# Unread matmuls in TensorE's waits around the first mixture, and earlier hand-overs at its end

## What was changed

Four things are changed.

1. *Unread matmuls.* In `delta_rule`, `turns` of 3 and 7 stand in step 24 (behind `solve(Rp)` and behind `correct`), 2 in step 25 ahead of the routing product, 6 ahead of the last `rank` and 38 behind it. In `feed_forward` a new `turns` writes `hb[0]`: 8 behind the first matmul of totals, 52 between the two mixtures, behind the wait for the last `w_lo` pieces.
2. *Output by halves, ahead of a split.* The last quarter of `layer2` is sorted by half, with a semaphore of its own for `acc[0]`; `output` signals each half, POOL waits for each before its scatter. DVE does `output` ahead of `split_lo(e+1, 1-par, 1, 2)` instead of behind it.
3. *SP's registers.* `extra` stands ahead of the waits for the scatters.
4. *First rows by thirds.* The first layer 1 of tile 0 waits for each third `kd` of `xl` just ahead of the matmuls that read it.

```diff
+TURNS_ROUTED, TURNS_GATHERED, TURNS_BETWEEN = 38, 8, 52
@@ delta_rule, TensorE, in step i
                 first_turns(3)
+                if i > PAIRS:
+                    turns(2)
...
                 first_turns(4)
+                if i == PAIRS:
+                    turns(3)
                 if post:
                     correct()
...
                 first_turns(4)
+                if i == PAIRS:
+                    turns(7)
                 if post:
                     pe.wait_ge(e_low, i)
                     solve(Ep, dz_full, False)
...
             every_step(body)
+            turns(6)
             rank(BATCHES)
+            turns(TURNS_ROUTED)
@@ feed_forward, SP
+            n, b = extra(sp, E - 1)
             for par in range(2):
                 sp.wait_ge(scattered[par], 32 * (E // 2))
-            n, b = extra(sp, E - 1)
@@ feed_forward, POOL, scatter
-                pool.sem_inc(pool_moves, 1)
                 for a in range(2):
+                    pool.wait_ge(s[("out0_ready", "out_ready")[a]], n)
+                    pool.sem_inc(pool_moves, 1)
@@ feed_forward, DVE, output and step
-                dve.wait_ge(s["acc_full"], n + 1)
                 before()
                 for a in range(2):
-                    last = dve.scalar_tensor_tensor(
+                    dve.wait_ge(s[("acc0_full", "acc_full")[a]], n + 1)
+                    dve.scalar_tensor_tensor(
...
-                last.then_inc(s["out_ready"], 1)
+                        .then_inc(s[("out0_ready", "out_ready")[a]], 1)
...
                 rows_lo(first, 1 - par, e + 1)
-                split_lo(e + 1, 1 - par, 1, 2)
...
                 output(first, par, par, e, places)
+                split_lo(e + 1, 1 - par, 1, 2)
@@ feed_forward, TensorE
+                order = [(f, sub) for f in range(2 * fp, 2 * fp + 2) for sub in range(2)]
                 if fp == 3:
-                    last.then_inc(s["acc_full"], 1)
+                    order.sort(key=lambda of: of[1])
...
+                    if f == E - 1:
+                        last.then_inc(s[("acc0_full", "acc_full")[sub]], 1)
+            def turns(n, w, x):
+                for _ in range(n):
+                    pe.matmul(hb[0][:], w, x, start=True, stop=True)
+
+            turns(TURNS_GATHERED, w1_of(w_hi, 0)[:, 0, 0:P], w1_of(w_hi, 0)[:, 0, 0:512])
...
             for half in range(2):
                 pe.wait_ge(w_lo_ready[half], 3 * E)
+            turns(TURNS_BETWEEN, hh[:, 3, 0:P], hh[:, 3])
             pe.wait_ge(first["out_ready"], E)
...
-                if f == 0:
+                if f == 0 and not (isinstance(t, int) and t == 0):
                     pe.wait_ge(m_t_lo, 3 * (t + 1))
...
                 for kd in range(3):
+                    if f == 0 and isinstance(t, int) and t == 0:
+                        pe.wait_ge(m_t_lo, kd + 1)
```

More of the change, by code:

```diff
@@ L1026, in feed_forward @@
         w_lo_ready = [sem("w_lo_ready0"), sem("w_lo_ready1")]
-        names = ("t_full", "t_hi", "t_lo", "h_full", "h_hi", "h_lo", "acc_full", "out_ready")
+        names = ("t_full", "t_hi", "t_lo", "h_full", "h_hi", "h_lo", "acc_full", "out_ready", "acc0_full", "out0_ready")
         first = {k: sem(k) for k in names}
@@ L1148, in gather, with scatter @@
                                             oob_is_err=False).then_inc(gathered[which], 16)
-            def scatter(which, par, ids):
-                pool.sem_inc(pool_moves, 1)
+            def scatter(s, n, which, par, ids):
                 for a in range(2):
+                    pool.wait_ge(s[("out0_ready", "out_ready")[a]], n)
+                    pool.sem_inc(pool_moves, 1)
                     pool.indirect_dma_start(x2_rows, index(ids[:, a:a + 1]), rows_out[:, 2 * par + a], None,
@@ L1175, in step @@
                     split_lo(e + 1, 1 - par, c)
-                pool.wait_ge(first["out_ready"], e + 1)
-                scatter(par, par, scatter_ids[:, par])
+                scatter(first, e + 1, par, par, scatter_ids[:, par])
                 def one_more(k, n):
@@ L1185, in one_more @@
                     pool.wait_ge(scattered[par], 32 * (j + 1))
-                    pool.wait_ge(more["out_ready"], n + 1)
-                    scatter(2, par, more_ids)
+                    scatter(more, n + 1, 2, par, more_ids)
                 further(pool, e, one_more)
@@ L1319, in output @@
             def output(s, which, par, n, before):
-                dve.wait_ge(s["acc_full"], n + 1)
                 before()
                 for a in range(2):
-                    last = dve.scalar_tensor_tensor(
+                    dve.wait_ge(s[("acc0_full", "acc_full")[a]], n + 1)
+                    dve.scalar_tensor_tensor(
                         out=rows_out[:, 2 * par + a], in0=acc[a][:, 0:DM],
                         scalar=rows_in[:, par, a * ROW + DM:(a + 1) * ROW],
-                        in1=rows_in[:, par, a * ROW:a * ROW + DM], op0=ALU.mult, op1=ALU.add)
-                last.then_inc(s["out_ready"], 1)
+                        in1=rows_in[:, par, a * ROW:a * ROW + DM], op0=ALU.mult, op1=ALU.add)\
+                        .then_inc(s[("out0_ready", "out_ready")[a]], 1)
             rows_lo(first, 0, 0)
@@ L1422, in layer2 @@
                 pe.wait_ge(s["h_lo"], 4 * n + fp + 1)
-                for f in range(2 * fp, 2 * fp + 2):
-                    for sub in range(2):
-                        col = (f % 2) * BLOCK + sub * P
-                        for q, (a, b) in enumerate(PARTS):
-                            h, w = (hh, hl)[a], (w_hi, w_lo)[b]
-                            last = pe.matmul(acc[sub][:, 0:DM], h[:, fp, col:col + P], w2_of(w, par)[:, f],
-                                             start=(f == 0 and q == 0), stop=(f == E - 1 and q == 2))
-                if fp == 3:
-                    last.then_inc(s["acc_full"], 1)
+                order = [(f, sub) for f in range(2 * fp, 2 * fp + 2) for sub in range(2)]
+                if fp == 3:
+                    order.sort(key=lambda of: of[1])
+                for f, sub in order:
+                    col = (f % 2) * BLOCK + sub * P
+                    for q, (a, b) in enumerate(PARTS):
+                        h, w = (hh, hl)[a], (w_hi, w_lo)[b]
+                        last = pe.matmul(acc[sub][:, 0:DM], h[:, fp, col:col + P], w2_of(w, par)[:, f],
+                                         start=(f == 0 and q == 0), stop=(f == E - 1 and q == 2))
+                    if f == E - 1:
[4 more added lines that the diff above has]
+            turns(TURNS_GATHERED, w1_of(w_hi, 0)[:, 0, 0:P], w1_of(w_hi, 0)[:, 0, 0:512])
             transposes(first, 0, 0, 0, 1)
```

## The computation

```python
# 1: for each batch and head, position by position
y[:, :, t] = einsum('bhd,bhde->bhe', q[:, :, t], state)
v_old = einsum('bhde,bhd->bhe', state, kt)
state = state + bt * einsum('bhd,bhe->bhde', kt, vt - v_old)
# 2: first mixture, E = 8, D = 384, F = 1024; x is the 3072 x 384 result of 1
do_compute = x @ w_skip > 0
e_idx = argmax(xc @ w_gate, axis=1)          # gate_w: its softmax weight
y[mask] = gate_w[mask, None] * (maximum(xc[mask] @ w1[e], 0) @ w2[e])
out[do_compute] = xc + y
# 3: second mixture, one expert for all rows, 384 -> 2048 -> 384
h = maximum(x @ w_in, 0.0)
out = h * h @ w_out
```

## Where the time went without the edit

| | |
|---|---|
| median of three runs | 974.9 us |
| the profiled execution's own time | 973.0 us |
| its span | 971.0 us |
| mean granted TensorE clock | 0.974 |
| busy: TensorE, VectorE, ScalarE, GpSimd | 94%, 51%, 46%, 32% |

### Profiler output for the unedited kernel

How to read it: one execution, slowest core, us unless ns; L and a number is a source line. 1 busy time by engine, 2 the same in 40 slices (tenths; PEclk the granted TensorE clock), 3 DMA queues, 4 the chain that set the end, 5 groups by cost and what they waited for, 6 DMA issues and landing times.

```text
span 971.0 us, 27385 instructions
## 1 busy us (share of the span) xinstructions
PE 911.8 (94%) x11591; PEld 826.6 (85%) x11592; DVE 498.4 (51%) x994; ACT 444.8 (46%) x803; POOL 310.3 (32%) x305
## 2 busy tenths in 40 slices
PE   8999999999999982999999399999999999999998
PEld 4888888888888871999999289899999899898897
DVE  5666767777676653445545543333333333343332
ACT  5666666675666660455454333333333333332322
POOL 6456567666667653255454200000000000000000
PEclk9999999999999995899999599999999999999999
DMA  7333433644342211265655500010100200100200
GB/s 209 114 114 99 129 107 101 194 126 126 115 117 78 81 41 36 93 216 170 245 210 199 196 1 1 8 58 1 55 12 1 65 0 0 65 0 0 65 1 32
DMA packets 39223, 84.45 MB, mean 87 GB/s; under 512 B 9656, under 2 KB 29786, under 8 KB 36816
## 3 DMA queue, kind: packets, MB, share of 16 engines
q1 hardware_dynamic: 36176, 77.89, 25.3%
q0 software_dynamic: 2944, 5.05, 1.6%
HBM read 67.16 MB, written 17.42 MB: 87 GB/s over the span
## 4 chain that ended last, share of the span: by engine, by line
PE 82%; DVE 7%; DMA 5%; issue 2%; ACT 2%; POOL 1%; DVEq 0%; SPq 0%; POOLq 0%; ACTq 0%
PE h L1492 21%; PE acc L1508 21%; PE h L1416 5%; PE bX L806 4%; PE bX L823 3%; PE acc L1428 3%; DMA raw<-wts 3%; PE bU L827 3%; PE yb L896 3%; PE mb L880 3%; PE yb L889 3%; PE kb L917 3%; PE gB L846 2%; PE gA L846 2%; DVE X L657 2%
## 5 line engine op out<-in xcount | busy, mean ns | idle before, releaser
L1379 DVE SCALAR_TENSOR_TENSOR sqr<-h,relu 128x512 f32<-128x512 f32 x96 | 66.5, 692 | 186.9 <-ACT relu L1266 186.9
L1266 ACT ACTIVATE relu<-h 128x512 f32<-128x512 f32 x96 | 57.4, 598 | 195.0 <-PE h L1492 194.8
L1508 PE MATMUL acc<-w_hi,hl 128*128 128x384 f32 x384 | 129.8, 338 | 0.0
L1508 PE MATMUL acc<-w_hi,hh 128*128 128x384 f32 x384 | 129.6, 338 | 0.0
L1508 PE MATMUL acc<-w_lo,hh 128*128 128x384 f32 x384 | 129.1, 336 | 0.0
L657 DVE TENSOR_TENSOR X<-bX,cst 128x512 f16<-128x512 f32 x120 | 82.7, 689 | 89.3 <-PE bX L806 89.3
L1492 PE MATMUL h<-xh,w_hi 128*128 128x512 f32 x288 | 115.9, 402 | 1.4 <-DVE xl L1361 1.4
L1492 PE MATMUL h<-xh,w_lo 128*128 128x512 f32 x288 | 114.8, 398 | 0.0
L1492 PE MATMUL h<-xl,w_hi 128*128 128x512 f32 x288 | 114.6, 398 | 0.0
L1382 DVE TENSOR_TENSOR hl<-sqr,hh 128x512 fp32r<-128x512 f32 x96 | 66.5, 693 | 67.1 <-ACT hh L1268 67.1
L1268 ACT ACTIVATE hh<-sqr 128x512 fp32r<-128x512 f32 x96 | 60.7, 633 | 73.2 <-DVE sqr L1379 73.2
(11 more groups left out here) (161 smaller groups left out, 1938.4 us busy)
## 6 DMA issues: line engine op xcount, KB each, us to landing
raw<-wts SPq DMA_DIRECT2D x18, 1536.0 KB, 7.1
kq<-kqT SPq DMA_DIRECT2D x24, 448.0 KB, 4.0
R<-kv SPq DMA_DIRECT2D x24, 384.0 KB, 4.2
x_rows<-xs SPq DMA_DIRECT2D x48, 192.0 KB, 4.2
rows_in<-x_rows SPq DMA_DIRECT2D x8, 768.0 KB, 4.7
kn<-k_rows SPq DMA_DIRECT2D x24, 192.0 KB, 2.7
out<-rows_out SPq DMA_DIRECT2D x24, 192.0 KB, 1.9
raw_w<-first_w SPq DMA_DIRECT2D x24, 128.0 KB, 3.4
```

Source lines behind the costliest of these rows:

```text
L1266: act.activation(relu[:, f % 2], hb[f % 2][:], ACT.Relu).then_inc(m_relu, 1)
L1379: dve.scalar_tensor_tensor(out=sqr[:, f % 2], in0=hb[f % 2][:], scalar=0.0, in1=relu[:, f % 2], op0=ALU.max, op1=ALU.mult).then_inc(m_sqr, 1)
L1508: last = pe.matmul(acc[sub][:, 0:DM], h[:, f % 4, sub * P:(sub + 1) * P], w[1][:, f // 8].rearrange("p (f d) -> p f d", f=8)[:, f % 8], st ...
```

## Forecast, written ahead of the run

TensorE, busy for 94% of the span, was taken to bound the kernel. Gains and loss, 1.7 + 1.5 + 3.4 - 3.0 = 3.6 us, gave 969.4 (profiled) or 971.3 (median), middle 970.5 us, range 966 to 975.

## Timing with the edit

The edit saved 0.67% of the run time.

The changed kernel takes 971.5 us (median of 20 runs, 963.1 to 975.6), the kernel before took 974.75 in 20 runs beside it (971.8 to 985.0). The ratio is 0.9933, with a 95% interval of 0.9907 to 0.9958: some 0.7% faster, inside the 1% that was forecast. The profiled execution took 972.7 us with a span of 970.9, the same as before (971.0). So the first question is where a gain went that the profile of one execution does not show.

The account below looks back on a forecast made before the run.

Parts of the forecast that it names:

- the load's lateness being absorbed: Sign of a wrong prediction: the later load of half 1 in the first mixture's loop costs nothing, instead of 3 us.
- 1a, the delta rule's end: Unread matmuls keep full clock in the last delta-rule steps, shortening three matmul groups; gain 1.7 us.
- all on the path to the table write, the read-back and the gather: Claim at the delta rule's end that the whole 1.76 us saved there reaches the gather.
- 1b, the gathered rows: Unread matmuls fill the wait for gathered rows; the clock falls once more, gain 1.5 us out of 0 to 3.5.
- The rule of the Trainium skill: Clock halves only after a whole idle monitor stretch; at the gathered rows this would give the full 3.5 us.
- 1c, 4 and the clock: Between the mixtures, 52 unread matmuls and first rows by thirds let layer 1 start at full clock; gain 3.4 us.
- the rows land about 2 us earlier: Claim for the second mixture's rows: earlier outputs and SP registers land them near 547, about 2 us earlier.
- 2, the loop: In the first mixture's loop, output ahead of the split makes the load of half 1 later; loss 3 us.
- I take 0.8 in five steps less 1: How the loop's loss of 3 us was set, the load being on a chain with little slack.
- all of it comes: Rival: clock holds at both waits and earlier scatters pay for the late load; 9.6 us, 963.4 to 965.3, chance 0.25.
- The slower rivals: The late load decides, 976.3 to 978.2, chance 0.17; the unread matmuls don't hold the clock, 979 to 981, chance 0.05.

Follow-up runs that it names:

- experiment 10: The changed kernel with six unread matmuls at step 1, without three of the last four table writes (computation left out); 961.1 us, one run.
- experiment 1: The kernel before with only the unread matmuls of the change added; 973.2 us against 981.4, ratio 0.9946.
- experiment 3: The changed kernel with six unread matmuls around the first `solve(Rp)` of step 1 (the early fill); 964.3 us, ratio 0.9852.
- experiment 4: The changed kernel with more unread matmuls at the gathered rows: 50 instead of 38, 14 instead of 8, 5 behind the transposes; 968.5 us, ratio 0.9874.
- experiment 8: The changed kernel with both the six unread matmuls of experiment 3 and the larger fill at the gathered rows of experiment 4; 967.9 us, ratio 0.9885.
- experiment 7: The kernel of experiment 3 with the first store of gate weights 4.4 us earlier; 966.0 us, ratio 0.9867.
- experiment 6: The kernel of experiment 3 without the 52 unread matmuls between the mixtures; 967.1 us, ratio 0.9908.
- experiment 12: The kernel of experiment 3 without the thirds: the second mixture's first layer 1 waits for all of `xl`; 971.3 us, one run.
- experiment 5: The kernel of experiment 3 with the third low piece of half 1 split ahead of the outputs again; 968.4 us, ratio 0.9901, on another chip.
- experiment 11: The kernel of experiment 3 without the 38 unread matmuls behind the last `rank` and the eight behind the first totals; 975.7 us, ratio 0.9943.

## Afterwards

### Why the prediction was right, and where its steps were not

The forecast of 970.5 is 1 us from the median, but that closeness is luck. The sum was 3.6 us, and the stages of the profiles gained 7.4; the early fall, which was not in it, took as much away again in the profiled run and, by their clock, in ten others of the 20. The forecast lies between the groups, near 964 and 973, where only three runs are. The prediction's own last line names the load's lateness being absorbed as a sign that it is wrong, and by item 2 below that sign came.

*1a, the delta rule's end (+1.7).* Right in its place: the three groups took 1.10, 0.55 and 0.88 as forecast, and from the last `solve(Rp)` to the last `rank` it is 11.20 instead of 12.60, 1.4 less. Wrong in "all on the path to the table write, the read-back and the gather": only 0.47 reached the gather. The read-back follows the first of four writes (experiment 10), and that first write does not wait for the last routing product: it comes 9.45 us behind the last `solve(Rp)`, before 9.58. It could have come at 8.83, as in seven of the experiments, but VectorE waited 0.65 us for the landing of the writes before. So the term should have been 0.1 to 0.8. The read-back behind the first write varies by 2 us between kernels, so one pair of profiles does not fix it closer.

*1b, the gathered rows (+1.5).* In the profiled execution it was 0.4: the clock fell at 389.8 and layer 1 ran at half for its first 4.8 us; the 36 took 6.67, before 7.11. That it would fall once more was the forecast's guess. Where it came back earlier (experiments 1 and 3, 4.52) the gain is 2.6; in the other four kernels with the same fill there it was nothing (7.01 to 7.20). The mean over the seven is 0.8, so that 1.5 was too much. The rule of the Trainium skill that the prediction weighed (TensorE: Matmul & The Clock Gate, Part 1) gave the full gain; it was not seen, as the clock fell behind a wait of only 3.4 us and while the eight ran. With closer filled waits it held (experiments 4 and 8).

*1c, 4 and the clock (+3.4).* Measured 5.07 for the stage. The 52 started 2.04 us behind the last layer 2 where 3.2 was put in, and the clock did not fall in that gap, for which 1.0 was put in; of the ten kernels with the 52 it fell there in two (experiments 7 and 8) and cost 1.4 us. These two, 1.2 and 1.0, less 0.5 since the first 27 matmuls took 6.83 instead of 6.3, are the 1.7 us by which the term was too small. The 52 ended at 553.2, just behind the rows, which had landed 13.7 us behind the last layer 2, before 14.7 (experiment 6: without the 52 the transposes start no earlier): "the rows land about 2 us earlier" failed, it was 1.0. Counted from the last layer 2, the transposes start at 13.95 instead of 14.85, only 0.9 earlier. The scatter started earlier but took longer to land (6.19 against 4.29 us, experiment 6), and in every profile it landed shortly behind the load of `raw` beside it; that this load is the reason is argued, not shown. By parts: thirds 2.9, the 52 1.9 (experiments 12 and 6), and 0.3 left over for the rest.

*2, the loop (-3).* This is the step that failed most: "I take 0.8 in five steps less 1". The eight experts took 143.87 us instead of 145.71; at full clock 141.47 and 142.79. With the order undone it is 141.49 against 141.58 (experiment 5). A loss of 3 would have put the changed order at 145.8; without experiment 11, whose waits are of another kind, none of its profiles is above 143.0, and the kernel before has 142.8. In the changed kernel the chain of the loop runs through TensorE alone, at every expert; TensorE's waits for `xl` among the experts, forecast to rise to 5 us, are gone except for the very first. Being on the chain now was not proof of no slack: two paths were nearly equal. What spreads the kernels is mostly TensorE's waits for VectorE's `hl` and `xl` behind the first `xl`: 0, 1.0, 1.1 and 1.3 us in the four with the split first; none in four of those with the output first, and 0.7, 0.8, 1.4, 1.5 and 1.5 in five. Taken off, all but experiment 1 (142.6) lie between 141.1 and 141.9. What makes these waits come and go is open; three of the longest stand at the same place, behind a load of `raw` of 7.7 to 8.0 us, so the late load is not always free.

*What was not in it.* The fall at 31 us, 7.3 us in one execution and nothing in the next. It was probably in the three runs of the kernel before that stood ahead of the prediction, as 974.9 twice and 985.0; I took the middle between a profiled run and a median, and asked of neither what made 10 us between runs.

Of the rivals, "all of it comes" (963.4 to 965.3) is where six of the 20 runs of the changed kernel lie, and most runs of experiment 3 (964.3). Its mechanism was half right: the late load cost nothing and the clock held between the mixtures, but at the gathered rows it did not. The slower rivals fell: TensorE waited for nothing that the load made late, and all 52 ran at full clock (12.07 us).

### What to carry to other kernels

Before a gain of a few microseconds is priced, ask what makes the runs of one kernel differ, and price the change within one group; a place where the clock stands on the edge can be worth as much as the change (six matmuls at step 1 brought the ratio to the kernel before from 0.9933 to 0.9852; on the kernel before itself they brought 0.9983, not clear of nothing). A fall in one profile is laid to an edit only if the edit stands ahead of it: the falls near 240 did not belong to the fills behind them. Let a consumer wait for the part that it reads first, above all where its wait stands next to another: the thirds brought 2.9 us, of which over half was clock that no longer fell. "On the chain" is not "without slack": an edit that makes a load later can make another path the last and cost nothing. An edit in the middle of a chain is priced from the event that everything follows, here the first of the queued writes, and a comparison of stages must end at an instruction that the change does not itself move.

### What the hardware showed that was not expected

**Table writes queue.** Four indirect writes of single words, issued 1.3 us apart, hold the read-back until 11.0 us behind the first, in the mean; behind one alone it came after 2.91. A pair took 6.0. That is (11.0 - 2.9) / 3 = 2.7 us for each further write, an estimate that takes the queue as empty at the first. DMA: Bandwidth & Descriptors of the Trainium skill (SWDGE vs HWDGE vs iDMA) says that only one queue is allotted to DMAs issued from GpSimd; the runs agree with a single queue and add the rate.

**Instruction loads can show.** The wait "for nothing" near 240 us is in twelve of the 14 profiles, 0.38 to 1.66 us long. Where it stands, 10 matmuls of the group of 32 are left (x10 in the row of experiment 4); in the nine kernels that have the six of the early fill ahead of it, 16 are left (x16 in the row of experiment 3). So its place goes by the count of instructions. Each time a piece of 16 KB of instructions began 2.2 to 2.6 us ahead of its end. At the three other such waits of experiment 11 one began 2.3 to 3.0 us ahead. The clock fell behind the one near 240 where it was 1.24 and 1.66 us long (experiments 8 and 4), and held in the ten where it was 1.0 or less; but length alone does not decide it, as the changed kernel has a wait of 1.6 for nothing shown at 17 us and kept the clock. That TensorE waits for these pieces is thus supported by an edit that moved the place; why the length varies stays open. Runtime: NRT & Kernel Launch of the Trainium skill (Instruction fetch mechanics) has the stream fetched in blocks of 16 KiB through a queue of its own, mostly hidden. The size agrees (1.36 MB in 83 pieces in the changed kernel); hidden it was in most places, and it seems not in these.

**VectorE and GpSimd slow each other.** The changed kernel's VectorE and GpSimd at the end of the first mixture:

```profile
539.77 1.21 DVE L1312 TENSOR_TENSOR w_lo<-raw,w_hi 128x1024 fp32r<-128x1024 f32 x1
544.44 8.20 DVE L1312 TENSOR_TENSOR w_lo<-raw,w_hi 128x1024 fp32r<-128x1024 f32 x4 [3.46 <-ACT w_hi L1211]
```

```profile
540.24 1.66 POOL L1164 DMA_INDIRECT x_rows<-rows_out,scatter_ids  x1 [6.04 <-DVE rows_out L1332]
542.20 1.00 POOL L1164 DMA_INDIRECT x_rows<-rows_out,scatter_ids  x1 [0.31 <-issue]
543.20 4.79 POOL L1148 TENSOR_TENSOR w_lo<-raw,w_hi 128x1024 fp32r<-128x1024 f32 x2
```

A split alone takes VectorE 1.21 us. Of the four in 8.20 us only the first ran beside GpSimd's two and took 4.64; the other three took 1.22 to 1.23 each. It is not so at every overlap: among the experts one of VectorE's splits took 2.99, and seven took 1.22 to 1.23, where GpSimd's beside them took 2.60 to 2.66 instead of 2.4. The scatter issued during VectorE's split took 1.66, the one behind it 1.00.

**The clock is not decided by the work alone.** The same instructions with the same waits (0.52 and 0.95 us at 29 to 31 us) kept the clock in one execution and lost it for 17 us in another. TensorE: Matmul & The Clock Gate of the Trainium skill (Part 1) says that the monitor runs freely and does not start with the kernel. The groups of runs are in keeping with that; no run here tests it.
